# Query steps one slot earlier, both query gathers ahead of the weight conversion, and the last two projections between the first combined products

**Profile.** One profiled execution on the slowest core, in us unless ns is written; L12 is line 12 of the kernel. 1 busy time (PEld: TensorE's weight loads), 2 busy tenths in 40 slices (PEclk: granted clock), 3 DMA queues, 4 the chain that ended last, 5 costly groups with the idle time before them and its releaser, 6 DMA issues. The chain is left out here.

```text
span 1364.4 us, 33124 instructions
## 1 busy us (share of the span) xinstructions
PE 1306.2 (96%) x12146; PEld 1054.4 (77%) x12146; DVE 958.7 (70%) x1842; ACT 611.8 (45%) x1335; POOL 1017.4 (75%) x1356
## 2 busy tenths in 40 slices
PE   7899999999999999999999889999999997699998
PEld 6778787877787787787777668888888886477877
DVE  7966777777777777777775766767676666676665
ACT  6543344433455443445555444343434343455542
POOL 8876776767767777777655998787878785888772
PEclk9999999999999999999999999999999999899999
DMA  5443334343333443333223210111101010010101
GB/s 164 116 142 111 120 107 119 121 119 118 106 111 108 142 123 119 100 111 105 95 87 103 70 70 26 68 34 55 50 26 70 25 47 24 0 47 24 47 1 69
DMA packets 61069, 112.55 MB, mean 82 GB/s; under 512 B 7152, under 2 KB 31984, under 8 KB 60912
## 3 DMA queue, kind: packets, MB, share of 16 engines
q1 hardware_dynamic: 60912, 110.45, 25.9%
HBM read 105.66 MB, written 4.77 MB: 81 GB/s over the span
## 5 line engine op out<-in xcount | busy, mean ns | idle before, releaser
L1761 POOL TENSOR_TENSOR w_lo<-w_raw,w_hi 128x384 fp32r<-128x384 f32 x288 | 291.3, 1032 | 189.0 <-ACT w_hi L1515 188.3
L1826 POOL TENSOR_TENSOR h_lo<-g,h_hi 128x512 fp32r<-128x512 f32 x144 | 185.2, 1294 | 96.7 <-ACT h_hi L1592 96.5
L1508 ACT ACTIVATE h_hi<-psum 128x512 fp32r<-128x512 f32 (+1 forms) x144 | 84.9, 589 | 324.2 <-DVE psum L1121 260.5
L1592 ACT ACTIVATE h_hi<-g 128x512 fp32r<-128x512 f32 x144 | 90.6, 634 | 238.7 <-PE psum L919 131.1
L919 PE MATMUL psum<-h_hi,w_hi 128*128 128x512 f32 x432 | 170.7, 395 | 13.0 <-DVE acc L1286 6.2
L872 PE MATMUL psum<-h_hi,w_hi 128*128 128x512 f32 x423 | 173.6, 410 | 1.8 <-DVE h_lo L1139 1.8
L853 PE MATMUL psum<-x_hi,w_hi 128*128 128x512 f32 (+1 forms) x432 | 167.2, 387 | 5.8 <-issue 5.0
L919 PE MATMUL psum<-h_lo,w_hi 128*128 128x512 f32 x432 | 169.3, 392 | 0.0
L919 PE MATMUL psum<-h_hi,w_lo 128*128 128x512 f32 x432 | 169.2, 392 | 0.0
L853 PE MATMUL psum<-x_lo,w_hi 128*128 128x512 f32 (+1 forms) x432 | 166.7, 386 | 0.0
L853 PE MATMUL psum<-x_hi,w_lo 128*128 128x512 f32 (+1 forms) x432 | 166.7, 386 | 0.0
(11 more groups left out here) (151 smaller groups left out, 2921.2 us busy)
## 6 DMA issues: line engine op xcount, KB each, us to landing
w_raw<-w SPq DMA_DIRECT2D x192, 384.0 KB, 3.1
alpha_q<-qa SPq DMA_DIRECT2D x48, 256.0 KB, 4.1
k_raw<-kk SPq DMA_DIRECT2D x48, 128.0 KB, 3.5
v_sb<-v SPq DMA_DIRECT2D x48, 96.0 KB, 2.9
probs<-prob_scratch SPq DMA_DIRECT2D x12, 256.0 KB, 3.9
probs<-prob_scratch SPq DMA_DIRECT2D x4, 768.0 KB, 4.0
out<-result SPq DMA_DIRECT2D x9, 256.0 KB, 3.5
out<-xa SPq DMA_DIRECT2D x9, 256.0 KB, 2.0
```

The lines of the kernel that those rows point to most:

```text
L1508: act.activation(h_at(h_hi, x_hi, g)[:, cols], h_bank[g % 2][:, cols], ACT.Relu if g < PLAIN else ACT.Copy).then_inc(hh_made, 1)
L1592: act.activation(h2_hi[:, b % H_RING, :], g32[:, b % G_RING, :], ACT.Copy).then_inc(block_hi_made, 1)
L1761: op = pool.tensor_tensor(w_lo[:, g % RING, cols], w_raw[:, g % RAW, cols], w_hi[:, g % RING, cols].bitcast(F32), ALU.subtract)
L1826: pool.tensor_tensor(h2_lo[:, b % H_RING, :], g32[:, b % G_RING, :], hi, ALU.subtract).then_inc(block_lo_made, 1)
```

**Timings so far.**

- time, profiled execution: 1366.32 us
- its span: 1364.4 us
- TensorE busy: 1306.2 us (96%)
- VectorE busy: 958.7 us (70%)
- ScalarE busy: 611.8 us (45%)
- GpSimd busy: 1017.4 us (75%)
- TensorE busy, 260 to 360 us: 99.09 of 100 us, granted clock 1.00
- TensorE busy, 765 to 785 us: 14.77 of 20 us, granted clock 0.91
- TensorE busy, 785 to 805 us: 15.75 of 20 us, granted clock 1.00
- GpSimd busy, 785 to 805 us: 18.90 of 20 us
- first w2_hi conversion (ScalarE, L1576): starts at 784.46 us

**Computes.**

```python
# decayed linear attention, q k v alpha: [4, 8, 768, 48]
state = alpha[:, :, t, :, None] * state + einsum('bhd,bhe->bhde', k[:, :, t], v[:, :, t])
y[:, :, t] = einsum('bhd,bhde->bhe', q[:, :, t], state)
x = y as (3072 tokens, 384)
# experts: N=3072, D=384, E=4, F=1024
p = domain_probs / (domain_probs.sum(-1) + 1e-9)
x = sum over e of p[:, e:e+1] * (maximum(x @ w1[e], 0) @ w2[e])
# second layer pair: 384 -> 2048 -> 384
h = x @ w_in
out = (h * clip(h + 3, 0, 6) / 6) @ w_out
```

**Patch.** The query steps of a chunk begin in the slot of the score visit before it, instead of one slot later, with other shares. ScalarE gathers both query parts ahead of the conversion of weights, where the second gather stood behind it and other work. The projections of the last two slots stand between the products of group 0 (after P0 and after P9), and the drain of their sums (`collect`) and the second layer's weights of group 0 move behind some of that group's mixes and copies. From group 1 on VectorE takes the unit 4 ahead of block 5.

```diff
--- before.py
+++ after.py
@@ -67,7 +67,7 @@
 
 MASKS = ((1, None), (2, None), (3, None), (3, 0), (3, 1), (4, None), (5, 0), (5, 1))
 
-Q_SHARE = {2: (4, 3), 3: (2, 3, 2), 4: (2, 2, 2, 1), 5: (0, 3, 1, 2, 1)}
+Q_SHARE = {3: (2, 3, 2), 4: (2, 2, 2, 1), 5: (1, 2, 2, 2, 0)}
 K_SHARE = {2: (6, 6), 3: (6, 3, 3), 4: (5, 3, 2, 2), 5: (5, 2, 1, 2, 2)}
 
 
@@ -106,11 +106,11 @@
 STATE_AT = {state_slot(n): n for n in range(PER_TILE, CHUNKS)}
 
 
-def spread(share, lead, early):
+def spread(share, lead, early, after):
 
     at = {}
     for n in range(PER_TILE + lead, CHUNKS):
-        first = score_slot(n - lead) + 1
+        first = score_slot(n - lead) + after
         width = score_slot(n - lead + 1) - first
         step = early if n == PER_TILE + lead else 0
         for i, count in enumerate(share[width]):
@@ -123,8 +123,8 @@
 Q_BEFORE = PER_TILE + 1
 Q_EARLY = 4
 K_BEFORE = PER_TILE + 2
-Q_AT = spread(Q_SHARE, 1, Q_EARLY)
-K_AT = spread(K_SHARE, 2, 0)
+Q_AT = spread(Q_SHARE, 1, Q_EARLY, 0)
+K_AT = spread(K_SHARE, 2, 0, 1)
 
 
 PROBS_AT = {max(E_START[t] + FT * (e - 1), 0): (t, e) for t in range(FIRST) for e in range(EXPERTS)
@@ -950,12 +950,14 @@
                     attend(STATE_AT[g])
                 if g >= BEHIND:
                     project(g - BEHIND)
-            for g in range(SLOTS - BEHIND, SLOTS):
-                project(g)
             for q in range(GROUPS + 1):
                 if q == 0:
                     for name, *_ in PRODUCTS:
                         product(q, name)
+                        if name == "P0":
+                            project(SLOTS - 2)
+                        if name == "P9":
+                            project(SLOTS - 1)
                 elif q == GROUPS_E:
                     for n in range(NU):
                         unit(q - 1, n)
@@ -1376,7 +1378,6 @@
                     for part in ((0,), (1,), (2,), (3, 4), (5, 6), (7,), (8,), ())[g - BUILD_FROM]:
                         combinations(0, part)
             hidden_lo(SLOTS - 1)
-            collect(len(PHASES) - 1)
             for q in range(GROUPS + 1):
                 beside = 0 < q < GROUPS and q != GROUPS_E
                 if q == GROUPS_E or q == GROUPS:
@@ -1386,6 +1387,8 @@
                             combinations(q, n - 2)
                 if q < GROUPS:
                     mix(q, 0, 2, 1, sums[2], sums[4], stage(q, 0), ALU.add)
+                    if q == 0:
+                        dve.wait_ge(hl_made, made(SLOTS - 1))
                     mix(q, 1, 3, 1, sums[1], sums[5], stage(q, 0), ALU.add)
                     if beside:
                         accumulate(q - 1, 0)
@@ -1395,9 +1398,13 @@
                     mix(q, 2, 6, 2, sums[5], sums[5], stage(q, 1), ALU.add)
                     mix(q, 3, 7, 3, sums[4], sums[4], stage(q, 0), ALU.add)
                     finish_block(q, 0)
+                    if q == 0:
+                        collect(len(PHASES) - 1)
                     if beside:
                         accumulate(q - 1, 1)
                     mix(q, 4, 9, 4, stage(q, 1), sums[2], stage(q, 2), ALU.subtract)
+                    if q == 0:
+                        dve.wait_ge(out_free, K3 * len(PHASES))
                     mix(q, 5, 10, 4, sums[3], sums[1], stage(q, 1), ALU.add)
                     finish_block(q, 1)
                     if beside:
@@ -1409,9 +1416,11 @@
                     if beside:
                         accumulate(q - 1, 3)
                     finish_block(q, 4)
+                    if beside:
+                        accumulate(q - 1, 4)
                     finish_block(q, 5)
                     if beside:
-                        for n in range(4, NU):
+                        for n in range(5, NU):
                             accumulate(q - 1, n)
 
         @block.scalar
@@ -1626,7 +1635,8 @@
                 if g in STATE_AT:
                     split_x(STATE_AT[g])
                 if g + 1 in SCORE_AT:
-                    gather_q(SCORE_AT[g + 1], MERGED[0])
+                    for l in MERGED:
+                        gather_q(SCORE_AT[g + 1], l)
                 if SPLIT_EARLY <= g + SPLIT_AHEAD < SLOTS:
                     weights_hi(g + SPLIT_AHEAD)
                 if g in SCORE_AT:
@@ -1639,8 +1649,6 @@
                     n = SCORE_AT[g - 1]
                     if not first_of_seq(n) and not last_of_seq(n):
                         decay_state(n)
-                if g + 1 in SCORE_AT:
-                    gather_q(SCORE_AT[g + 1], MERGED[1])
                 if g >= BUILD_FROM:
                     for name in (("P4", "P0", "P2"), ("P13", "P11", "P14"), ("P3", "P7"), ("P1", "P8"), ("P5", "P12"),
                                  ("P9",), ("P6", "P10"), ())[g - BUILD_FROM]:
@@ -1662,6 +1670,9 @@
                     for name in SPLITS[-3:]:
                         combined_hi(q, name)
                     keep_sum(q, 1)
+                elif q == 0:
+                    keep_sum(q, 0)
+                    keep_sum(q, 1)
                 else:
                     keep_sum(q, 0)
                     second_hi(q)
@@ -1673,6 +1684,10 @@
                 keep_sum(q, 2)
                 if of_experts(q):
                     keep_sum(q, 3)
+                    if q == 0:
+                        second_hi(q)
+                        forms_hi(q + 1, 0)
+                        forms_hi(q + 1, 1)
                     for j in range(NB - 1):
                         block_hi(q, j)
                 else:
```

**Estimate beforehand.** The prediction took TensorE to bound the kernel, busy for 1306.2 us of the 1364.4 us span. Its sum was 1366.7 - 6.5 (visits) + 2.5 (seam) = 1362.7 us, with a range of 1358.0 to 1367.2 us.

**After the run.** The edit saved 0.72% of the run time.

The changed kernel took 1356.04 us (median of 4 runs, 1355.10 to 1360.02), the kernel before 1366.79 us beside it: a ratio of 0.9928, 95% interval 0.9906 to 0.9950, or 10.7 us less. The profiled execution took 1355.1 us, its span is 1353.2 us.

What follows compares the result with a forecast made beforehand.

Steps and rivals of the forecast that it cites:

- the visits: Score slots between 60 and 760 us: gathering both query parts first and earlier query steps remove TensorE's waits, 6.5 us gained.
- the seam: Near 780 us, from the last projections into group 0's products: the new order gives back 2.5 us.
- Two remedies for one delay: Score slots: both gathers first plus a query step out of VectorE's last slot together remove nearly all waits, 6.5 us.
- The wait before P14: Near 780 us: TensorE, through with its projection at about 780.9 us, waits until about 783.7 for GpSimd's b_lo and its copy.
- the first unit: After the first products: it starts at about 803.4 us instead of 800.91, as GpSimd gets its inputs later.
- its strongest way to the other side: Gaps of about 3 us near 780 us lower the clock, GpSimd's delay carries on, half the gathers still wait: 1368.5 us.
- the late weights: Near 780 us: ScalarE's w2_hi moves from 784.46 to about 789.4 us, delaying GpSimd and the first unit, 2.5 us lost.

**Why the prediction was wrong.**

It said 1362.7 us and at the lowest 1358.0; the change brought 1356.0. The direction was right, but the gain of 10.7 us was more than two and a half times the forecast 4.0 us. The main cause of the gain is that TensorE's score products no longer come late behind the gathered query parts: 9.8 us, against 6.5 us in the forecast. The largest error is a gain of 4.2 us that the forecast did not have at all.

1. **A part of the diff was not priced: the order of the last accumulations.** The sum had two terms, the visits and the seam, and nothing for VectorE taking unit 4 ahead of block 5 in the last groups. Five groups fell from 23.1 to 22.46 us each and the one ahead of them by 0.5 us, 3.6 us in all, and 0.6 us in the tail, 4.2 us in all. With that order alone put back the kernel took 1359.5 instead of 1356.0 us, and the 23.06 us a group returned. In the profile before it stood as a wait of TensorE, 1.9 us in 6 times, and the prediction did not look at that stretch.

2. **The visits: the mechanism was right, the size was not.** The prediction took 6.5 us out of the 7.2 us that the list of waits shows for TensorE waiting for gathered query parts. Measured, the stretch with all the visits (slots 0 to 131) took 641.7 instead of 651.5 us, 9.8 us less. This is the main cause of the measured gain, and the proof is that with both the query steps and the gathers put back the stretch took 651.5 us again and the kernel 1364.7 us. The list was a lower bound: the 12 visits that it names lost 8.0 us, as each costs 0.06 to 0.07 us more than its idle time, and the others lost 2.1 us in delays of 0.1 to 0.2 us that are in no row (about 0.2 us of this was taken back elsewhere).

3. **Two remedies for one delay.** The prediction gave the gain to both together, and that held in a sharper sense than it said. With only the gathers ahead of the weight conversion the stretch gained 9.0 us, with only the earlier query steps 7.7 us, with both 9.8 us. With the steps taken earlier, VectorE is done 0.5 us sooner in the slot before and ScalarE starts its whole chain 0.5 us earlier; then the gather behind the conversion makes the product only 0.25 us late.

4. **The seam: what was forecast came, and more behind it.** The prediction said that filling the waits ahead of the last projections would not help, as P14 waits for GpSimd's low parts anyway and the conversion of the second layer's weights comes too late for GpSimd: 2.5 us lost. The wait before P14, the fourth product of the first group, was 2.61 us (forecast about 2.8). In the kernel with the seam in its new order but the query steps and gathers as before, the seam kept the old granted clock of 0.98 and took 2.6 us more than before (77.20 against 74.64 us); the first unit started at 803.7 us, forecast 803.4. In the profiled run of the change it was 4.2 us, because the clock there was 0.91 and the matmuls between the waits were slower. The prediction had that only as its strongest way to the other side. With the seam alone put back the kernel took 1352.5 us instead of 1356.0: the seam part of the change is a loss of 3.5 us by the medians, and of 2.6 to 5.5 us by the traces of the five kernels with the new order.

5. **Why the seam loses is settled in part.** With both projections ahead of P14 and the second layer's weights converted early, GpSimd did not stand for these weights, and still the first unit came 33.0 us behind the start of the last slot (30.1 before; 32.7 with the change's order at the old clock, 34.3 at 0.91), and the kernel took 1356.1 us, as with the change. VectorE's drain of three sums, 1.87 us, then stood in front of the mixes that P5, the eleventh product, waits for (3.68 us). So the forecast's reason, the late weights, is not enough: taking it away brought nothing that could be told from the clock, and the late drain was there in both. What late weights would cost with the drain at its old place was not measured.

Together, from the traces: -1.0 (the start, chance) - 9.8 (visits) + 4.2 (seam) - 0.3 - 3.6 - 0.6 (groups and tail) = -11.1 us, against 11.2 us between the spans.

**What to carry to other kernels.**

Price every hunk of a diff, the two-line ones first: a reordering inside a loop counts once for each turn. Read the cost of a wait on a saturated engine from the pitch between starts, or from the same stretch in visits with and without it, since the list of waits leaves out short delays and the restart behind each. Where one transition looks idle, ask which engine sets its end before filling the bottleneck's gaps: here TensorE's waits could be filled, but GpSimd and VectorE got their inputs later by it.

**What the runs showed of the hardware.**

A wait of TensorE shown as 0.33 us cost 0.6 us, and one shown as 0.69 us cost 0.75 us; the first matmul behind a wait is recorded with 0.47 to 0.50 us instead of 0.39, at the full clock.

The granted clock at the seam differed between traces of the same order of instructions: 0.98, 0.96, 0.92 and 0.91, with 77.2 to 80.2 us for the same stretch. The Trainium skill, in "TensorE: Matmul & The Clock Gate", Part 1 ("What's actually happening"), says that the number of slow matmuls at the start of one kernel changes from run to run. These traces are of different kernels that share the order of the seam, at its place in the middle of the run, and they show such a change too: one to four stretches with matmuls of 0.63 us instead of 0.39.

Every seam has a gap of 3.45 to 3.48 us ahead of slot 143, and the new order has waits of 2.6, 2.1 and 2.3 to 2.7 us behind it. Of five seams with these waits two kept 0.96 and 0.98 and three came to 0.91 or 0.92; the two in the old order, with no wait over 1.64 us behind the gap, stayed at 0.98. In the changed kernel slow stretches came behind the gap and, within 2 us of the restart, behind each of the waits of 2.61, 2.12 and 2.70 us. In the seams at 0.96 and 0.98 the matmuls behind the gap of 3.46 us itself stayed at 0.39 us, and slow ones came only later, behind waits of 2.1 to 2.7 us. So neither the gap nor a wait of this size has the same effect in every execution. What decides it from one to the next was not tested.
